# Routing stage: rows of the first unit found from ranks and keys, column tables made later, gate products moved into the first unit

**Profile.** The page is one execution under the profiler, slowest core; times in us unless marked ns, Lnnn a source line. Parts: engine busy times, 40 slices in busy tenths (PEclk is TensorE's granted clock), DMA queues, the critical chain, the costliest instruction groups (busy, mean ns, idle before and its releaser), DMA issues. The chain is left out here.

```text
span 824.8 us, 18130 instructions
## 1 busy us (share of the span) xinstructions
PE 812.7 (99%) x5870; PEld 740.4 (90%) x5871; DVE 639.7 (78%) x984; ACT 510.7 (62%) x1067; POOL 214.6 (26%) x239
## 2 busy tenths in 40 slices
PE   8999989999999999999999999999999999999997
PEld 7777768889999999999999999899999999999997
DVE  8999849999998998999899999765446364736554
ACT  5666777667667666665766766735446364636554
POOL 6325534321111111111111333033222223222211
PEclk9999999999999999999999999999999999999999
DMA  8999953225325223424332667569896859793540
GB/s 238 256 279 268 319 155 92 72 58 187 107 92 175 93 98 116 140 89 140 127 102 89 203 198 254 203 206 395 327 333 238 301 185 386 254 388 131 189 140 34
DMA packets 86142, 157.91 MB, mean 191 GB/s; under 512 B 8027, under 2 KB 23533, under 8 KB 86096
## 3 DMA queue, kind: packets, MB, share of 16 engines
q1 hardware_dynamic: 58384, 100.82, 37.8%
q10 hardware_dynamic: 23744, 45.69, 15.6%
q0 software_dynamic: 3968, 10.82, 3.6%
HBM read 117.97 MB, written 40.70 MB: 192 GB/s over the span
## 5 line engine op out<-in xcount | busy, mean ns | idle before, releaser
L1342 POOL TENSOR_TENSOR ew_l<-ew_raw,ew_h 128x512 fp32r<-128x512 f32 x48 | 62.3, 1298 | 272.4 <-DVE poly L1569 268.1
L1262 PE MATMUL y_ps<-wout_h,g_h 128*128 128x392 f32 (+1 forms) x388 | 131.9, 340 | 0.4 <-DVE g_l L1560 0.4
L1264 PE MATMUL y_ps<-wout_h,g_l 128*128 128x392 f32 (+1 forms) x388 | 131.4, 339 | 0.0
L1263 PE MATMUL y_ps<-wout_l,g_h 128*128 128x392 f32 (+1 forms) x388 | 131.3, 339 | 0.0
L1262 PE MATMUL h_ps<-xT_h,win 128*128 (+1 forms) x288 | 113.3, 394 | 1.2 <-DVE diff L1550 0.8
L1264 PE MATMUL h_ps<-xT_h,win 128*128 (+1 forms) x288 | 113.4, 394 | 0.0
L1263 PE MATMUL h_ps<-xT_l,win 128*128 (+1 forms) x288 | 112.8, 392 | 0.0
L1749 DVE SCALAR_TENSOR_TENSOR ex_hT_l<-e_bank,ex_hT_h 128x512 fp32r<-128x512 f32 x48 | 33.2, 691 | 100.3 <-ACT ex_hT_h L2033 100.3
L1569 DVE COPY_PREDICATED poly<-large,diff 128x512 f32<-128x512 uint8 x96 | 72.0, 750 | 17.5 <-DVE poly L1565 17.5
L1450 ACT ACTIVATE g_h<-poly 128x512 fp32r<-128x512 f32 x96 | 61.5, 640 | 30.9 <-DVE poly L1569 30.8
L1936 PE MATMUL e_bank<-ex_xT_h,w_ex 128*128 128x256 f32 x285 | 80.0, 281 | 0.0
(11 more groups left out here) (257 smaller groups left out, 1981.9 us busy)
## 6 DMA issues: line engine op xcount, KB each, us to landing
w_raw<-in_w ACTq DMA_DIRECT2D x26, 1536.0 KB, 11.4
ew_raw<-in_w SPq DMA_DIRECT2D x48, 256.0 KB, 2.7
w_h<-ew_h SPq DMA_DIRECT2D x48, 256.0 KB, 2.2
w_l<-ew_l SPq DMA_DIRECT2D x48, 256.0 KB, 2.0
w_ex<-w_h SPq DMA_DIRECT2D x8, 1536.0 KB, 7.9
w_ex<-w_l SPq DMA_DIRECT2D x8, 1536.0 KB, 13.3
kv_sb<-in_kv SPq DMA_DIRECT2D x24, 384.0 KB, 6.2
krT_sb<-in_krT SPq DMA_DIRECT2D x44, 192.0 KB, 5.9
```

Source lines behind the costliest of these rows:

```text
L1262: pe.matmul(out, lh, rh, start=start, stop=False, skip_group_check=apart)
L1263: pe.matmul(out, lh, rl, start=False, stop=False, skip_group_check=apart)
L1264: return pe.matmul(out, ll, rh, start=False, stop=stop, skip_group_check=apart)
L1342: pool.tensor_tensor(ew_l[:, slot, :], raw, ew_h[:, slot, :].bitcast(F32), ALU.subtract).then_inc(ew_l_made, 1)
```

**Timings so far.**

| | before |
|---|---|
| median of 3 runs | 827.62 us |
| the profiled execution's own time | 826.58 us |
| its span | 824.8 us |
| TensorE (PE) busy | 812.7 us (99% of the span) |
| VectorE (DVE) busy | 639.7 us (78%) |
| ScalarE (ACT) busy | 510.7 us (62%) |
| GpSimd (POOL) busy | 214.6 us (26%) |
| granted TensorE clock | 0.999 of full speed |

**Reference program.**

```python
xn = x / (np.linalg.norm(x, axis=-1, keepdims=True) + 1e-06)
logits = xn @ en.T / tau                       # x: 3072 x 384, 8 experts
expert_idx = np.argmax(logits, axis=1)
probs = np.exp(logits - logits.max(-1, keepdims=True))
probs /= probs.sum(-1, keepdims=True) + 1e-09
gate_w = probs[np.arange(N), expert_idx]
for e in range(E):
    mask = expert_idx == e
    h = np.maximum(x[mask] @ w1[e], 0.0)       # 384 -> 1024
    out[mask] = gate_w[mask, None] * (h @ w2[e])   # 1024 -> 384
```

**Patch.** The rows of the first unit's two columns are found from a key (32 times the expert, plus the tile of the token's rank in its expert) by products with two columns (`first_ps`); the tables of all 32 columns are made behind that, in a second pass of 24 products (`id_ps`). The load of the first weights is issued by SyncE instead of ScalarE. The gates' arithmetic and their 24 products (`turn_gates`) move into the first unit of the expert stage. The counts of `fill` change as shown.

```diff
@@ -959,9 +963,11 @@
...
-        id_ps = h_ps[0][:, 0:COLS]
+        first_ps = h_ps[0][:, 0:2]
+        id_ps = y_ps[0][:, 0:COLS]
         gate_ps = bank7[:, 0:2 * COLS]
-        GROUP = NT // 3
+        GROUP = NT // 4
+        KEYS = 32.0
@@ -993,25 +999,22 @@
...
             act.activation(norm[:, 0, :], sumsq[:, :], ACT.Sqrt).then_inc(norm_made, 1)
-            act.wait_ge(h_done, KF * CH)
-            act.wait_ge(units_known, 1)
-            e = act.value_load(expert_at[0:1, 0:1], min_val=0, max_val=E - 1)
-            load_unit(act, w_raw, w1, w1_loaded, e, 0)
-            act.activation(table_in[:, :], bias[:, 0:1], ACT.Exp, scale=0.0)
             act.wait_ge(slot_made, 1)
-            for n in range(2 * GROUP, NT):
-                far = act.activation(apart[:, n - 2 * GROUP, :], row128[:, :], ACT.Square, bias=slot[:, n:n + 1], scale=-1.0)
+            for n in range(3 * GROUP, NT):
+                far = act.activation(apart[:, n - 3 * GROUP, :], row128[:, :], ACT.Square, bias=slot[:, n:n + 1], scale=-1.0)
             far.then_inc(last_hot, 1)
             act.wait_ge(last_hot, 1)
-            act.activation(oh_slot[:, 2 * GROUP:NT, :], apart[:, :, :], ACT.Relu, bias=ones[:, 0:1],
+            act.activation(oh_slot[:, 3 * GROUP:NT, :], apart[:, :, :], ACT.Relu, bias=ones[:, 0:1],
                            scale=-2.0).then_inc(last_hot, 1)
+            act.activation(table_in[:, :], bias[:, 0:1], ACT.Exp, scale=0.0)
             act.wait_ge(w1_loaded[0], 16)
             for n in range(SPLITS):
                 cols = slice(n * STEP, (n + 1) * STEP)
                 act.activation(unit_h[:, cols], unit_raw[:, cols], ACT.Copy).then_inc(w1_high, 1)
-                if n == 0:
-                    act.wait_ge(shifted, 1)
-                    act.activation(ex[:, :, :], below[:, :, :], ACT.Exp).then_inc(ex_made, 1)
+
+        def raise_logits(act):
+            act.wait_ge(shifted, 1)
+            act.activation(ex[:, :, :], below[:, :, :], ACT.Exp).then_inc(ex_made, 1)
 
@@ -1023,19 +1026,24 @@
...
             fill(pe, h_ps[1], ident, 33)
-            for third in (0, 2, 1):
-                pe.wait_ge(ids_placed, 1 if third == 0 else 2)
-                if third == 2:
+            pe.wait_ge(ids_placed, 1)
+            for group in range(4):
+                if group == 3:
                     pe.wait_ge(last_hot, 2)
                 else:
-                    pe.wait_ge(slot_hot, third + 1)
-                for n in range(third * GROUP, (third + 1) * GROUP):
-                    last = pe.matmul(id_ps, oh_slot[:, n, :], rhs_id[:, n, :], start=(n == 0), stop=(n == 2 * GROUP - 1))
-                if third == 0:
+                    pe.wait_ge(slot_hot, group + 1)
+                for n in range(group * GROUP, (group + 1) * GROUP):
+                    last = pe.matmul(first_ps, oh_slot[:, n, :], rhs_first[:, n, :], start=(n == 0), stop=(n == NT - 1))
+                if group < 2:
                     fill(pe, h_ps[1], ident, 2)
             last.then_inc(ids_turned, 1)
-            fill(pe, h_ps[1], ident, 13)
-            turn_gates(pe, 0)
+            fill(pe, h_ps[1], ident, 27)
+            pe.wait_ge(y_copied, NT)
+            for at in (0, PART):
+                pe.wait_ge(ids_placed, 2 + at // PART)
+                for n in range(at, at + PART):
+                    last = pe.matmul(id_ps, oh_slot[:, n, :], rhs_id[:, n, :], start=(n == 0), stop=(n == NT - 1))
+            last.then_inc(ids_turned, 1)
             fill(pe, h_ps[1], ident, 6)
@@ -1096,50 +1098,27 @@
             later(dve.tensor_scalar(npair[:, 1, :], npair[:, 0, :], ROUND, None, ALU.add))
             step(dve.tensor_scalar(ntile[:, 1, :], ntile[:, 0, :], ROUND, None, ALU.add))
             later(dve.tensor_tensor_scan(pend[:, :], npair[:, 1, :], rounder[:, :], 0.0, ALU.add, ALU.subtract))
-            step(dve.tensor_tensor_scan(tend[:, :], ntile[:, 1, :], rounder[:, :], 0.0, ALU.add, ALU.subtract))
-            later(dve.tensor_tensor(past[:, :, :], wide(tile_ids[:, 0:COLS // 2], E),
-                                    pend[:, :].unsqueeze(1).to_broadcast([P, COLS // 2, E]), ALU.is_ge))
             step(dve.tensor_scalar(pair_rows[:, :], npair[:, 1, :], ROUND, 2.0, ALU.subtract, ALU.mult))
-            later(dve.tensor_reduce(unit_of[:, :], past[0:1, 0:NPAIR, :], AX.X, ALU.add))
-            step(dve.scalar_tensor_tensor(out=solo[:, :], in0=ntile[:, 1, :], scalar=ROUND, in1=pair_rows[:, :],
-                                          op0=ALU.subtract, op1=ALU.subtract))
-            dve.tensor_scalar(expert_at[:, 0:NPAIR], unit_of[:, :], float(E - 1), None, ALU.min).then_inc(units_known, 1)
-            later(dve.scalar_tensor_tensor(out=base[:, :], in0=tend[:, :], scalar=ROUND, in1=ntile[:, 1, :],
-                                           op0=ALU.add, op1=ALU.subtract))
-            later(dve.scalar_tensor_tensor(out=solo_end[:, :], in0=pend[:, :], scalar=-2.0, in1=tend[:, :],
-                                           op0=ALU.mult, op1=ALU.add))
-            step(dve.tensor_tensor(past_solo[:, :, :], past[:, :, :],
-                                   solo[:, :].unsqueeze(1).to_broadcast([P, COLS // 2, E]), ALU.mult))
-            later(dve.tensor_tensor(solo_at[:, :], solo_end[:, :], solo[:, :], ALU.subtract))
-            later(dve.tensor_scalar(is_solo, solo_ids[:, :], solo_end[:, E - 1:E], None, ALU.is_lt))
-            step(dve.tensor_reduce(skipped[:, :], past_solo[:, :, :], AX.X, ALU.add))
-            later(dve.tensor_tensor(upto[:, :, :], wide(solo_ids[:, :], E),
-                                    solo_at[:, :].unsqueeze(1).to_broadcast([P, E, E]), ALU.is_ge))
-            step(dve.tensor_tensor(group_at[:, :].rearrange("p (j t) -> p j t", t=2),
-                                    tile_ids[:, :].rearrange("p (j t) -> p j t", t=2), wide(skipped[:, :], 2), ALU.add))
-            step(dve.tensor_tensor(upto[:, :, :], upto[:, :, :],
-                                   pair_rows[:, :].unsqueeze(1).to_broadcast([P, E, E]), ALU.mult))
-            step(dve.tensor_reduce(solo_group[:, :], upto[:, :, :], AX.X, ALU.add))
-            step(dve.tensor_tensor(solo_group[:, :], solo_group[:, :], solo_ids[:, :], ALU.add))
-            step(dve.copy_predicated(group_at[:, ST - E:ST], is_solo, solo_group[:, :]))
+            step(dve.tensor_tensor(past[:, :, :], wide(tile_ids[:, 0:COLS // 2], E),
+                                   pend[:, :].unsqueeze(1).to_broadcast([P, COLS // 2, E]), ALU.is_ge))
+            step(dve.tensor_reduce(unit_of[:, :], past[:, :, :], AX.X, ALU.add))
+            dve.tensor_scalar(expert_at[:, 0:NPAIR], unit_of[0:1, 0:NPAIR], float(E - 1), None, ALU.min).then_inc(units_known, 1)
+            later(dve.scalar_tensor_tensor(out=key_first[:, :], in0=unit_of[:, 0:1].to_broadcast([P, 2]), scalar=KEYS,
+                                           in1=tile_ids[:, 0:2], op0=ALU.mult, op1=ALU.add))
 
             dve.wait_ge(ranked, 1)
-            step(dve.scalar_tensor_tensor(out=place[:, :, :], in0=wide(base[:, :], NT), scalar=float(P),
-                                          in1=rank_ps.rearrange("p (e n) -> p e n", e=E), op0=ALU.mult, op1=ALU.add))
-            step(dve.tensor_tensor(place[:, :, :], place[:, :, :], onehot[:, :, :], ALU.mult))
+            step(dve.tensor_tensor(place[:, :, :], rank_ps.rearrange("p (e n) -> p e n", e=E), onehot[:, :, :], ALU.mult))
             step(dve.tensor_reduce(pos[:, :], by_tile(place), AX.X, ALU.add))
-
             step(dve.tensor_scalar(tile_of[:, 0, :], pos[:, :], 1.0 / P, 0.5 / P - 0.5, ALU.mult, ALU.add))
             step(dve.tensor_scalar(tile_of[:, 1, :], tile_of[:, 0, :], ROUND, ROUND, ALU.add, ALU.subtract))
             dve.scalar_tensor_tensor(out=slot[:, :], in0=tile_of[:, 1, :], scalar=-float(P), in1=pos[:, :],
                                      op0=ALU.mult, op1=ALU.add).then_inc(slot_made, 1)
-
-            def ids_of(at, end):
-
-                step(dve.tensor_tensor(in_tile[:, at:end, :], wide(tile_of[:, 1, at:end], COLS),
-                                       group_at[:, :].unsqueeze(1).to_broadcast([P, end - at, COLS]), ALU.is_equal))
-                dve.tensor_tensor(rhs_id[:, at:end, :], in_tile[:, at:end, :], wide(ids[:, at:end], COLS),
-                                  ALU.mult).then_inc(ids_placed, 1)
+            step(dve.scalar_tensor_tensor(out=key[:, :], in0=pick[:, :], scalar=KEYS, in1=tile_of[:, 1, :],
+                                          op0=ALU.mult, op1=ALU.add))
+
+            step(dve.tensor_tensor(in_first[:, :, :], wide(key[:, :], 2),
+                                   key_first[:, :].unsqueeze(1).to_broadcast([P, NT, 2]), ALU.is_equal))
+            dve.tensor_tensor(rhs_first[:, :, :], in_first[:, :, :], wide(ids[:, :], 2), ALU.mult).then_inc(ids_placed, 1)
@@ -1147,41 +1126,73 @@
                                   row128[:, :].unsqueeze(1).to_broadcast([P, GROUP, P]),
```

(137 more changed lines are left out.)

**Predicted.** TensorE's queue was taken to bound the routing stage. Boundary 3.9, first block 0.6, gate products 2.6 and later loads 0.5 sum to 7.6 us; 827.6 + 7.6 gives 835.2 us, 80% range 831.0 to 838.0.

**Effect.** Run time went up by 1.3%.

The kernel after takes 838.38 us (median; 837.29 to 841.24) against 827.42 us of the kernel before (826.98 to 829.03): a ratio of 1.0132, 95% interval 1.0112 to 1.0152. It is slower by 11 us. The profiled executions have spans of 824.8 and 835.5 us, so the 10.7 us can be followed in the two traces.

A forecast was written before the change was run, and what follows sets the result against it.

The forecast's parts named there:

- TensorE's queue bounds the routing stage: Routing stage: TensorE's fills and products, not VectorE's chain, set the boundary, passed near 545.4 instead of 541.5 us: +3.9 us.
- earlier row numbers bring nothing: Routing stage: first unit's rows known about 0.7 us earlier, no gain, since the expert stage waits for every engine.
- the first block of products ends 0.6 us later: Behind the boundary: the last third of the weights' low part is made after both token splits, +0.6 us.
- the 24 gate products add 2.6 us in the first unit: Between the first unit's two products, where TensorE had no gap: 0.11 us each, +2.6 us.
- the term for the second expert's loads: Expert stage: gates known later delay the second expert's loads, with DMA then saturated, +0.5 us.
- The rival that the granted clock does it: Rival named with the experiments: the granted clock, low at the boundary (0.56 at 543 to 546), is the main cause; no chance given.
- The way to the other side: Routing stage: cheaper fills or one-hots already waiting bring the boundary 4 us earlier, mostly eaten later: 826 us; chance of faster 0.07.

**Why the prediction was right in direction and too small.**

The main cause of the 11 us (838.38 instead of 827.42 us) is shown: a longer queue of TensorE work ahead of the block boundary, at which all engines wait for each other, and gates that come late. With only the fills trimmed from 33 and 27 to 20 and 12 the changed kernel took 833.38 us; with only the gates put back into the routing stage, 833.11 us; with both, 828.92 us, a ratio to the kernel before of 1.0011 (0.9982 to 1.0039).

- That TensorE's queue bounds the routing stage, and that 27 fills and 24 column products move the boundary by 3.9 us: right. From the first fills to the first transposes behind the boundary it took 22.30 us instead of 18.29, +4.0; with the fills trimmed, 18.54.
- That earlier row numbers bring nothing: right. They came 1.1 us earlier (0.7 were forecast), the gathers were done 5 us ahead of the boundary, and with both costs removed the kernel is no faster than before.
- That the first block of products ends 0.6 us later and the 24 gate products add 2.6 us in the first unit: 3.2 us forecast, 3.8 measured (18.21 instead of 14.44 us for the unit). The gate products took 2.6 us. Almost all of the rest is the first block, which ends 4.2 instead of 3.1 us behind the first transposes. The reason that was given, VectorE's last part of the weights' split, is not the one that the trace shows: it was ready at 549.11 us, and TensorE used it only at 549.42, because its own transposes and 8 identity products ran in part at 1.2 GHz. With the clock kept up by repeated columns TensorE does wait 0.4 us for that split, and the unit is as long (18.20 us).
- The step that failed is the term for the second expert's loads, "DMA is then saturated, and I add 0.5 us". The mechanism was right, the size was not: it measured 4.4 us. The loads were issued 8.7 us later (559.98 instead of 551.25 us) while TensorE was 7.4 us later by then (it began the first unit's second products at 559.26 instead of 551.83 us), so they came 1.3 us later than TensorE did. They had next to no slack to cover that: before, SyncE's wait for their landing ended at about 569.4 us, and TensorE began the second unit's second products at 569.62. And they were 1.5 us longer under way (SyncE waited 18.7 instead of 17.2 us for the landing): DMA had stood empty from 556 to 560 us, and the single tile's loads, which wait for the gates too, now came 0.7 us behind them instead of 1.5. The two delays make the 2.7 us that TensorE waited, to 0.1 us. Afterwards it ran some 3 us at 1.2 GHz, which cost the other 1.7; the second unit took 22.28 instead of 17.89 us, +4.4.

The third and fourth units took 1.3 us less (46.24 instead of 47.50), for which the prediction had no term. This is not a part of the loads' term, for with the gates put back, where TensorE does not wait for these loads, they take 46.35 us, and 46.24 with the fills trimmed too.

Sum: 4.0 + 3.8 + 4.4 - 1.3, less 0.25 us by which that execution entered the stage earlier, is 10.7 us, the difference of the spans. That lateness of the gates alone stops TensorE is shown by the kernel before with the gates summed up 8.5 us later and no product moved: 832.74 us against 827.41, with a wait of 4.5 us for the second expert's weights. Why the loads wait for the gates at all can be read in the code, not in a trace: the second expert's weights have their place over the one-hots and tables of the routing stage, by the sizes declared there.

The rival that the granted clock does it fell: with the moving columns of the routing products repeated the clock stayed at 2.4 GHz around the boundary, where it had been at 1.2, and the changed kernel still took 837.86 us. The way to the other side, a boundary that comes with the rows 4 us earlier (826 us), did not open: the 33 fills took 7.3 us, as read, and VectorE waited 4.1 us for TensorE. The median lies 0.4 us above the range; the load term, 3.9 us too small, more than explains that, and the 1.3 us that came back hid a third of it.

**What to carry to other kernels.**

An instruction that only fills time is part of the queue: when the work it bridged gets shorter, count it again, or it becomes the bound. When a result is moved to a later place, follow everything that its semaphore releases, the loads into reused memory above all; ask how much slack each had, and price the lateness by the burst of DMA that follows, not by the result's own arithmetic. And a stage that starts when all engines have arrived gains nothing from an earlier result on an engine that is not the last to arrive.

**What the runs showed of the hardware.**

The granted clock fell to 0.50 while TensorE was busy without a gap. In the kernel after, the 24 products of 32 columns from 539.90 and the fills behind them ran back to back, and the clock went from 1.00 (540 to 543 us) to 0.56 (543 to 546). With the moving columns repeated (32 to 256 in these products, 2 to 128 in those for the rows) it stayed at 1.00 there at nearly the same pace: 24 products took 3.13 us with 256 columns and 2.83 with 32. The same held with the fills trimmed and the gates put back, where ten executions were taken of each: their mean granted clock was 0.989 to 0.993 without the repeats and 0.994 to 1.000 with them. A single trace does not settle such a question: with nothing but the gates' sum moved, the kernel before had 0.50 from 535 to 538 us, behind products at which its own trace shows 1.00. The Trainium skill, "TensorE: Matmul & The Clock Gate", Part 1, says that the clock has two states, half and full, and that activity releases the throttle; the two levels agree with the traces (0.50 and 1.00), while the fall here came under unbroken work.

In these traces a load took longer the sooner other loads followed it. SyncE waited 13.1 and 13.4 us for the second expert's weights to land in the two kernels where the single tile's loads were issued 6.8 and 5.7 us behind them, 15.9 us where they were issued 2.5 us behind, 17.2 us at 1.5 (the kernel before), and 18.7 to 20.0 us in the four kernels where they were issued 0.7 us behind. That sharing DMA is the reason is likely; no run changed the distance alone.

A faster piece ahead of a stretch that DMA bounds is given back in it. With the clock kept at 2.4 GHz the first unit won 2.9 us (15.73 instead of 18.59), and the third and fourth lost 2.2 us (48.48 instead of 46.24): ScalarE waited 3.33 us for the next weights there, while DMA's share was 1.04 to 1.06.
